# VectorE's order within a step: doublings of levels 3 to 6 ahead of the gate, state update behind the sums

**Trace summary.** How to read it: one execution, slowest core, us unless ns; L and a number is a source line. 1 busy time by engine, 2 the same in 40 slices (tenths; PEclk the granted TensorE clock), 3 DMA queues, 4 the chain that set the end, 5 groups by cost and what they waited for, 6 DMA issues and landing times.

```text
span 1103.4 us, 19955 instructions
## 1 busy us (share of the span) xinstructions
PE 957.4 (87%) x7328; PEld 766.1 (69%) x7328; DVE 673.8 (61%) x1058; ACT 447.7 (41%) x1013; POOL 373.5 (34%) x230
## 2 busy tenths in 40 slices
PE   0153488889898988989899999999999999999998
PEld 0032366667676676767677888888888888888887
DVE  7999687888787869776876343433334343343433
ACT  2032244545354444534455454644333333332322
POOL 8758397583655446463720000243000000000000
PEclk9999988899899989999999999999999999999999
DMA  8323333433233424152432130241101001010000
GB/s 242 92 46 73 101 108 75 137 75 113 43 87 71 122 47 125 44 121 47 107 70 47 28 128 1 67 120 44 58 1 57 0 0 57 0 57 0 29 1 29
DMA packets 63532, 73.54 MB, mean 67 GB/s; under 512 B 31840, under 2 KB 46560, under 8 KB 62048
## 3 DMA queue, kind: packets, MB, share of 16 engines
q1 hardware_dynamic: 49744, 60.97, 21.0%
q10 hardware_dynamic: 13712, 11.50, 3.7%
HBM read 56.71 MB, written 15.73 MB: 66 GB/s over the span
## 4 chain that ended last, share of the span: by engine, by line
PE 65%; DVE 21%; issue 6%; DMA 4%; ACT 1%; POOL 1%; SPq 0%; DVEq 0%; ACTq 0%; POOLq 0%
PE acc_ps L864 11%; PE acc_ps L866 10%; PE acc_ps L868 10%; PE h_ps L846 10%; PE h_ps L847 10%; PE h_ps L848 10%; DVE rkw L489 8%; DVE totals L477 4%; DVE coef L436 3%; DMA rkw<-dt_dram 3%; PE a_ps L788 2%; DVE e_rk L487 1%; DVE h_ps L542 1%; DVE state L498 1%; DVE g_lo L552 1%
## 5 line engine op out<-in xcount | busy, mean ns | idle before, releaser
L846 PE MATMUL h_ps<-x_hi,win_hi 128*128 128x512 f32 x576 | 229.1, 398 | 19.5 <-DVE g_lo L552 9.3
L552 DVE TENSOR_TENSOR g_lo<-h_ps,g_hi 128x512 fp32r<-128x512 f32 x192 | 132.2, 688 | 184.2 <-ACT g_hi L711 184.1
L864 PE MATMUL acc_ps<-g_hi,wout_hi 128*128 128x512 f32 x576 | 240.3, 417 | 1.1 <-DVE ys L580 1.1
L866 PE MATMUL acc_ps<-g_lo,wout_hi 128*128 128x512 f32 x576 | 231.1, 401 | 0.0
L868 PE MATMUL acc_ps<-g_hi,wout_lo 128*128 128x512 f32 x576 | 230.4, 400 | 0.0
L847 PE MATMUL h_ps<-x_lo,win_hi 128*128 128x512 f32 x576 | 226.9, 394 | 0.0
L848 PE MATMUL h_ps<-x_hi,win_lo 128*128 128x512 f32 x576 | 226.7, 394 | 0.0
L711 ACT CAST g_hi<-h_ps 128x512 fp32r<-128x512 f32 x192 | 112.7, 587 | 275.1 <-PE acc_ps L868 233.2
L846 PEld LDWEIGHTS h_ps<-x_hi,win_hi 128*128 128x128 f32 x576 | 110.3, 191 | 48.1 <-issue 17.4
L489 DVE TENSOR_TENSOR rkw<-rkw,totals 112x512 f32<-112x512 f32 x138 | 141.9, 1028 | 0.0
L545 DVE TENSOR_TENSOR h_ps<-h_ps,g 128x512 f32<-128x512 f32 x96 | 67.1, 699 | 109.3 <-ACT g L702 109.3
(11 more groups left out here) (83 smaller groups left out, 1021.5 us busy)
## 6 DMA issues: line engine op xcount, KB each, us to landing
rkw<-dt_dram SPq DMA_DIRECT2D x46, 288.0 KB, 5.0
nat<-nat_dram SPq DMA_DIRECT2D x10, 1152.0 KB, 5.5
stage<-wt_dram SPq DMA_DIRECT2D x20, 384.0 KB, 3.3
v_sb<-v_dram SPq DMA_DIRECT2D x24, 192.0 KB, 5.3
stage<-wt_dram ACTq DMA_DIRECT2D x12, 384.0 KB, 4.7
x_dram<-yt ACTq DMA_DIRECT2D x96, 48.0 KB, 1.7
z_dram<-ys SPq DMA_DIRECT2D x6, 768.0 KB, 3.9
xn<-z_dram SPq DMA_DIRECT2D x6, 768.0 KB, 5.3
```

The source lines that it names most:

```text
L552: nc.vector.tensor_tensor(g_lo[:, f % 2], h_ps[f % 2][:], g_hi[:, f % 2].bitcast(F32), ALU.subtract).then_inc(S["g_lo_ready"], 1)
L846: nc.tensor.matmul(h_ps[f % 2][:], win_hi[:, p, c, cols], x_hi[:, c], start=(c == 0), stop=False)
L864: nc.tensor.matmul(acc_ps[m][:], wout_hi[:, f // 2, f % 2, cols], g_hi[:, f % 2], start=(f == 0), stop=False)
L866: nc.tensor.matmul(acc_ps[m][:], wout_hi[:, f // 2, f % 2, cols], g_lo[:, f % 2], start=False, stop=False)
```

**Timings so far.**

| what | value |
|---|---|
| time, median of 3 runs | 1107.5 us (1105.29 to 1108.46) |
| the profiled execution: time, span | 1105.58 us, 1103.4 us |
| TensorE (PE) busy | 957.4 us, 87% |
| VectorE (DVE) busy | 673.8 us, 61% |
| ScalarE (ACT), GpSimd (POOL) busy | 447.7 us (41%), 373.5 us (34%) |
| a gate of layer 0 on VectorE (L542), mean | 694 ns |
| TensorE busy, tenths, 40 slices of 27.6 us | 0153488889898988989899999999999999999998 |
| VectorE busy, tenths | 7999687888787869776876343433334343343433 |

**Task.**

```python
# attention: a recurrence over 768 positions for 4 x 8 heads of size 48
for t in range(S):
    cur = einsum('bhd,bhe->bhde', u * k[t], v[t])
    y[t] = einsum('bhd,bhde->bhe', r[t], state + cur)
    state = w[t][..., None] * state + einsum('bhd,bhe->bhde', k[t], v[t])
x = y.transpose(0, 2, 1, 3).reshape(3072, 384)
# two feed-forward layers, w_in [384, 2048], w_out [2048, 384]
h = x @ moe_w_in;  x = where(h > 0, h, exp(min(h, 0)) - 1) @ moe_w_out
h = x @ moe2_w_in; x = (h / (1 + exp(-h))) @ moe2_w_out
```

**Change tried.** In the step loop of VectorE, `update`, `double` and `sums` stood in this order behind the gate of the step. Now the doublings of slots 2 and 3 (levels 3 to 6) are issued ahead of the gate, those of slot 1 (levels 0 to 2) stay behind it, and the state update comes last, behind doublings and sums. The instructions themselves, their number and those of the other engines stay as they were.

```diff
@@ -560,14 +560,19 @@
                     if f == FC - 3 and not end:
                         for c in range(KC):
                             low_x(n + 1, c)
+                    slots = carried_slots(layer, i, f)
+                    for t, b, s in slots:
+                        if s > 1:
+                            double(i + t, b, s)
                     if f < FC - 2:
                         gate(layer, n, f + 2)
                     elif not end:
                         gate(1 if last else layer, n + 1, f + 2 - FC)
-                    for t, b, s in carried_slots(layer, i, f):
+                    for t, b, s in slots:
+                        if s < 2:
+                            double(i + t, b, s)
+                        sums(i + t, b, s)
                         update(i + t, b, s)
-                        double(i + t, b, s)
-                        sums(i + t, b, s)
                     if f < FC - 2:
                         low_g(n, f + 2)
                     elif not end:
```

**Effect.** The edit cost 2.9% of the run time.

| what | before | after |
|---|---|---|
| time, median | 1106.55 us (4 runs) | 1139.54 us (1135.55 to 1142.14, 4 runs) |
| ratio, 95% interval | | 1.0293 [1.0258, 1.0329] |
| the profiled execution: time, span | 1105.58, 1103.4 us | 1135.55, 1133.4 us |
| TensorE busy | 957.4 us (87%) | 961.6 us (85%) |
| VectorE busy | 673.8 us (61%) | 684.0 us (60%) |

What follows compares the result with a forecast made beforehand. TensorE was taken to set the pace in attention steps except at batch heads, where it waits for VectorE; 14 us there and 23 at third slots gave 14 to 37, taken as 24: 1131 us, range 1112 to 1152.

Steps and rivals of the forecast that it cites:

- the sign: Whole kernel: slower, chance 0.83, against 0.10 for faster and 0.07 for within 0.3%.
- The wait at the head of a batch: TensorE's transposes at a batch's first slot: ten waits for VectorE, each 1.40 us longer by the sums, 14 us.
- The wait at the third slot: TensorE at a batch's third slot: update behind levels 0 to 2 ends 1.2 us late, 19 batches, 23 us.
- The way to the other side: Update ends before TensorE asks for it, only the earlier level 6 counts: about 1097 us; chance of faster 0.10.
- the earlier last doubling: Batch heads: level 6 without gate and update ahead of it, about 1.2 us at each of nine waits, 11 us.
- the likeliest case: Whole kernel: 1131 us, from taking 24 us of added time out of 14 to 37.
- its sum of 37 us: TensorE's waits at first and third slots: upper end of the added time, which lies between 14 and 37 us.
- delay counted twice: A TensorE held at the third slot reaches the next batch later, so the 23 us partly repeat the same delay.

Runs made afterwards that it cites:

- the first four experiments: Changed kernel with: update back in old place, 1120.0 us; doublings back behind the gate, 1145.66; update late in slot 3 only, 1130.71; late in slot 1 only, 1127.25.

**Why the prediction was right on the sign and short on the size.**

A batch's attention is carried in four slots, one to a step; TensorE's transposes open the first slot (the head of the batch) and the third.

**The main cause.** The state update, moved behind the early doublings and the sums, became what TensorE waits for. With this move alone, and the doublings where they had been, the kernel was 3.67% slower (1145.66 us against 1104.46), and TensorE waited for the update 28 times, 67.4 us. In the changed kernel it waited 26 times, 67.6 us; in the kernel before once, 3.4 us, and nine times, 27.7 us, for the last doubling. The prediction said that the transposes wait for the update as well as for the last doubling, and that the update now comes behind sums: right, and the waits at the changed kernel's transposes carry no other releaser.

**The wait at the head of a batch.** Predicted: each of ten waits longer by a sum of 1.40 us, 14 us in all. Measured: these waits grew from 31.1 to 34.1 us. The lengthening exists, but is hidden, since a TensorE held up at the third slot of the batch comes later to the head of the next. When the update of the second slot alone was put back, nothing waited at the third slot, and the waits at the head grew to 49.4 us. That is 12.3 us above the 37.1 of the run with the update put back in both slots, near the 14 predicted.

**The wait at the third slot.** Predicted: 1.2 us in each of 19 batches, 23 us. Measured: 33.5 us in 14 of them. This term was sized too small. The 1.2 us were read from batch 0 of a tile, where no sum stands in the step, and in batches 0 the wait was 1.06 to 1.72 us. In the odd batches a sum of 1.74 us stands ahead of the update as well, and most of them waited 2.2 to 5.3 us; the prediction named these sums and gave them no price. In batches 2, again without a sum, there was hardly any wait (once 0.28 us).

**What the prediction left out: the gate behind the doublings.** It counted the doublings' move ahead of the gate, if at all, as a small gain. With this move alone, the update in its old place, the kernel was 1.43% slower (1120.0 us against 1104.46). The larger part comes from levels 3 and 4 of the seven levels of doubling: those alone ahead of the gate cost 1.2%. In one such step the gate was held 6.1 us; ScalarE, which takes its work in order, sat 7.46 us in front of the cast of g and had the next exponentials behind it, VectorE paid 0.65 us at the split of g and 0.47 us at the next gate on its way to the last doubling, and TensorE waited 2.25 us for the split. From 140 to 660 us VectorE's idle time before the split rose from 47.7 to 59.0 us, and up to the last transposes TensorE's idle time rose from 42.9 to 52.9. That this chain makes the whole 1.2% is argued from these rows, not shown. Levels 5 and 6 alone ahead cost 0.59%, although ScalarE waited longer for the gate then (109.0 us against 72.0 with levels 3 and 4 ahead), so its waiting alone is not the price. Beside that 0.59% a product of level 5 went from 598 to 1376 ns in the mean. How much of that 0.59% is this lengthening, and how much the later gate, was not separated.

**The sum.** The parts aren't independent. Taken alone, late update and early doublings cost 3.67% and 1.43%; the whole change cost 2.93%. In waits, the early doublings add almost nothing once the update is late: from 140 us to the last transposes TensorE idled 42.9 us in the kernel before, 52.2 with the early doublings alone, 68.5 with the late update alone and 69.6 with both. Longer waits are therefore not why the late update alone came out slower than the whole change, which it did by little (the intervals touch). Its matmuls were slower: in the same stretch TensorE was busy 455.3 us, against 442.3 with the whole change and 439.0 before, at a mean granted clock of 0.90 against 0.92 and 0.94. Why the clock was lower with the late update alone stays open. Over the early doublings, the late update cost 0.93% in the fourth slot and 0.58% in the second.

**The way to the other side.** It wanted the update to end before TensorE asks for it, and the earlier last doubling to be worth 11 us. The 26 waits rule out the first. The second gain does not exist either: with the update put back it stands, with the gate, behind the last doubling, so that the chain ahead of the release was no shorter. With levels 5 and 6 alone ahead of the gate and the update in its old place, the waits at the head came to 31.3 us, all ended by the update, against 31.1 before.

The range of 1112 to 1152 us held the time of 1139.5; the likeliest case, 1131, was 8.5 us short. That it came so near is in part luck. The prediction cut its sum of 37 us to 24 for delay counted twice, without a row for the size of the cut. In the profiled executions the 30.0 us are made up of 3.0 at the heads (14 predicted), 33.5 at the third slots (23 predicted), 9.9 less in TensorE's other waits, most of it waits for the split of g, and 3.4 of slower matmuls. Two terms that were off by about 11 us each way, and two that were not in the sum at all, partly cancelled.

**What to carry to other kernels.**

Before an instruction is moved behind others on an engine that works in order, list every wait that its semaphore ends: here the update was waited for at two places on TensorE, and the one that had not idled before, with 1.3 us of slack in the batch that was read, took 14 of the 26 waits. An instruction that another engine needs before it can go on with its own queue (the gate here) is not filler to be put behind long work, even where its last consumer seems far away. And when two moves are made together, each is to be timed alone: here the early doublings added 1.1 us to TensorE's idle time beside the late update, and cost 1.43% without it.

**What the runs showed of the hardware.**

VectorE's products of two SBUF operands were held up beside GpSimd instructions, in the rows shown until the one beside which they began had ended. With the update in its old place and all four levels ahead of the gate, timeline of VectorE and GpSimd, and then the same place in the kernel before:

```profile
413.58 3.54 POOL L340 TENSOR_TENSOR prod<-nat 128x1536 f32<-128x1536 f32 x1 [9.21 <-DVE coef L436]
...
414.11 0.69 DVE L552 TENSOR_TENSOR g_lo<-h_ps,g_hi 128x512 fp32r<-128x512 f32 x1 [0.68 <-ACT g_hi L716]
414.72 2.44 DVE L477 TENSOR_TENSOR totals<-totals 112x8 f32<-112x8 f32 x1
```

```profile
408.43 3.54 POOL L340 TENSOR_TENSOR prod<-nat 128x1536 f32<-128x1536 f32 x1 [12.15 <-DVE coef L436]
...
410.22 0.70 DVE L542 SCALAR_TENSOR_TENSOR h_ps<-h_ps,g 128x512 f32<-128x512 f32 x1 [1.35 <-ACT g L706]
410.83 0.53 DVE L498 SCALAR_TENSOR_TENSOR state<-state,tot_c,a_ps 112x96 f32<-112x96 f32 x2
411.28 0.72 DVE L477 TENSOR_TENSOR totals<-totals 112x8 f32<-112x8 f32 x1
```

A product of 8 elements a partition took 2.44 us and ended at 417.16, 0.04 us after GpSimd's instruction; before the change it began later and took 0.72 us, ending 0.03 us after GpSimd's. The split of g, with one operand in PSUM, took its 0.69 us in the middle of GpSimd's 3.54. In the kernel before, gate and update, which have an operand in PSUM, came ahead of this product, so that it began 2.85 us into GpSimd's instruction, which the sums release; in the new order it began 1.14 us into it. The product of 2.39 us shown further up began at 329.56 and ended at 331.95, 0.55 us after the GpSimd instruction beside which it began, when GpSimd's next one had already started.

The Trainium skill states this in SBUF — State Buffer, section Who interferes with whom: a VectorE instruction with two inputs in SBUF contends with a GpSimd instruction that reads SBUF, one with a single SBUF input and outside the two-port modes does not, and a reduction on this chip never does. The traces agree: the product of 2.44 us and the split of 0.69 us are as above, and the sum of 128x1536 kept its mean within 1743 to 1746 ns in the kernel before, the changed one and the first four experiments; one that took 1.74 us at 321.89 in the changed kernel lay within a GpSimd instruction of 3.55 us.

TensorE's clock after a long wait: granted clock (the number behind the busy times) ahead of the wait of 5.29 us that ended at 337.28, just behind it, and later, changed kernel.

```profile
326.00:331.80 5.80, 5.80 (x45) 4.38 (x43) 3.98 (x5) 2.19 (x4) 2.27 (x2) 1.00 0.56 214
338.00:341.00 3.00, 3.00 (x60) 2.50 (x61) 3.00 (x4) 1.66 (x8) 2.92 (x3) 0.50 0.14 32
342.00:344.00 2.00, 2.00 (x11) 1.62 (x10) 0.77 (x3) 0.59 (x1) 1.60 (x3) 1.00 0.12 13
```

After it stood idle for 5.29 us TensorE had the lower level, 1.2 GHz, from 338 to 341 us, and 2.4 GHz again from 342. A wait can so cost more than its own length. How much more differs between these kernels; the stretch from 140 us to the last transposes, in the kernel before, the changed kernel, and with the late update alone:

```profile
140.00:621.86 481.86, 439.00 (x4387) 340.54 (x4383) 373.49 (x643) 229.71 (x587) 251.72 (x156) 0.94 0.34 83
```

```profile
140.00:651.86 511.86, 442.31 (x4371) 343.13 (x4370) 384.10 (x643) 229.93 (x587) 250.43 (x155) 0.92 0.31 78
```

```profile
140.00:663.80 523.80, 455.33 (x4380) 351.95 (x4377) 368.31 (x644) 231.62 (x587) 250.25 (x156) 0.90 0.30 76
```

The first two numbers behind the window are its length and TensorE's busy time. The changed kernel has 26.7 us more of idle time and 3.3 us more of busy time than the kernel before; with the late update alone it was 25.6 and 16.3 us. Why the clock was lower there was not measured.
